# A routed expert kernel on one Trainium2 core: how batch logits are turned, when masks, maxima and first queries come

## The chip, the cores and the metric

The kernel runs on one core of a Trainium2 chip. The metric is the time of one execution on the device, in microseconds (us). Of a kernel's timed runs the median is taken.

## The reference, cut to what matters

Three stages follow each other: windowed attention, a mixture of eight experts in which each token takes its two best, and a gated feed-forward layer.

```python
# attention: 4 batches, 8 heads, 576 tokens, head size 64
scores = scale * np.matmul(q, k.transpose(0, 1, 3, 2))
# heads 0-3: rel in [0, 32); heads 4-7: rel in [0, 128), rel % 4 == 0
scores = np.where(masks[None], scores, -1e9)
attn = softmax(scores)
x = matmul(attn, v)                         # -> 2304 x 512
# experts: E = 8, D = 512, F = 1024
noisy = x @ w_gate + np.log1p(np.exp(x @ w_noise)) * noise
top2 = the two largest of each row, with softmax weights
for e in range(E):                          # only the rows that chose e
    out[mask] += w[mask] * (np.maximum(x[mask] @ w1[e], 0) @ w2[e])
# gated layer, d_ff = 1536
g = x @ w_gate2; out = (g * sigmoid(g) * (x @ w_val)) @ w_out
```

## The kernel before, in words

**Attention** is cut into 24 tiles of 96 queries (six for each batch). Heads 4 to 7 have their tokens put in the order of their residue modulo 4, so that every head sees a short band of 128 keys. The function `attention` writes out steps t = 0 to 26 by hand for each engine. In step t, TensorE (PE) does the scores of tile t (L494), the transposition of the probabilities of tile t-1 (L509, in two halves s = 0 and 1), the transposition of the result x of tile t-2 (L523), the product with the values of tile t-1 (L545, called pv here), and the gate logits of tile t-2 (L559: sixteen numbers a token, eight plain and eight for the noise). Heads 0 to 3 give rows 0 to 15 of `ps_l` (the plain part), and heads 4 to 7, whose tokens are in the other order, rows 32 to 47.

VectorE (DVE) does in step t the sixteen instructions of the masked scores with their row maxima `nmax` (L848), then the division of tile t-1 by its row sums (L864, L866, L870), and the copies of the logits of tile t-2 into `turned` (L880 for the plain part, L882 for the other). ScalarE (ACT) copies the turned probabilities of t-1 (L1089, twice) and the turned x of t-2 (L1095), and then makes the exponentials of tile t (L1078). SyncE (SP) issues the loads of keys, queries and values two tiles ahead, as soon as the scores of tile t are done, and stores x to `xrows`. GpSimd (POOL) loads expert weights into `stage` and splits them in two parts (L1221, L1223).

At the start SP issues, in this order: keys 0, queries 0, the mask of tile 0, keys 1, queries 1, the constants `cfs`, values 0, the masks of tiles 1 to 5 in one transfer, values 1. DVE waits in step 1 for those masks (`masks_in`).

After the sixth tile of a batch (in steps 8, 14 and 20) PE turns the logits of the batch to one row a token: `to_rows` (L476) multiplies `turned`, 48 rows of 640 tokens, by a matrix `K_TWO` that also adds the two halves. DVE adds that to `lp` (`add_rows`, L891). For the last batch this comes in two parts, in step 25 and behind the last step.

Then the **routing** starts: softplus on ACT (L1066, L1068), the noisy logits (L819, L820), the best expert and its one-hot (`pick` L811 to L814, L822), the second best (L823, `pick`, L830), for the "early" thirteen columns of 128 tokens in step 24 (`t == TILES`), and for the five late ones behind the last step. Ranks by PE (L573), then the places of all tokens by DVE, the ids by PE (L581), and POOL gathers rows of x (L1273). `keep_warm` (L466, L471) is matmuls without use of their result.

Then come 43 **expert tiles** (L592 to L594 and others) and six groups of the gated layer (L722 to L724, L756 to L758).

Of the kernel before, what the change touches and what calls it, by code (L numbers as in the profile page):

```python
# [24 lines left out]
ALU = mybir.AluOpType  # L25
ACT = mybir.ActivationFunctionType
AX = mybir.AxisListType
P = 128
# [60 lines left out]
def build(nc, qt, kt, vt, cb, cm, cf, cr, ch, cn, wgn, noise, wexp, wffn, out, xrows, xsort, ysort):  # L89
    ctx = ExitStack()  # L90
    with ctx:
# [33 lines left out]
        nmax = sb("nmax", [QT, HEADS])  # L125
# [4 lines left out]
        ARENA = 10244 + TPB * PAIRS * P // 2  # L130
# [45 lines left out]
        turned = [part(NAT * P, 48) for _ in range(2)]  # L176
        masks = part(TPB * PAIRS * P // 2, QT).bitcast(BF16)
# [3 lines left out]
        soft = part(TT * E).rearrange("p (i e) -> p i e", i=TT)  # L181
        nl = part(TT * E).rearrange("p (i e) -> p i e", i=TT)
        assert at[0] <= 2 * PAIRS * (QT + P)
        work = [part(TT * E).rearrange("p (i e) -> p i e", i=TT) for _ in range(5)]
# [4 lines left out]
        assert at[0] <= ARENA - CB // 2 - 2 * NAT * P - KR - HF // 2 - TT * (E + 16) - TPB * PAIRS * P // 2, at[0]  # L189
# [38 lines left out]
        ps_rows = wide[1][:, 0, 320:320 + 16 * NAT]  # L228

# [13 lines left out]
        gate_in = sem("gate_in")  # L243
        masks_in = sem("masks_in")
# [20 lines left out]
        l_added = sem("l_added")  # L265
        t_cleared = sem("t_cleared")
# [98 lines left out]
        def _(sp):  # L365
# [10 lines left out]
            other_masks = slice(PAIRS * P, TPB * PAIRS * P)  # L376
            load_k(0, 0)
            load_q(0, 0)
            sp.dma_start(masks[:, first_mask], cm[:, first_mask]).then_inc(mask_in, 16)
            load_k(1, 1)  # L380
            load_q(1, 1)
            sp.dma_start(cfs[:], cf).then_inc(const_in, 16)
            load_v(0, 0)
            sp.dma_start(masks[:, other_masks], cm[:, other_masks]).then_inc(masks_in, 16)
            load_v(1, 1)
# [76 lines left out]
        def _(pe):  # L462
# [16 lines left out]

            def step(j, u, j3, c):  # L480
# [46 lines left out]
                if batch_ended(t) is not None:  # L527
                    b = batch_ended(t)
                    pe.wait_ge(t_cleared, 1)
                    pe.wait_ge(l_copied, TPB * (b + 1))  # L530
                    if b > 0:
                        pe.wait_ge(l_added, b)
                    to_rows(b, 0, NAT).then_inc(l_placed, 1)
# [31 lines left out]
            pe.wait_ge(l_copied, TILES)  # L565
            to_rows(BATCH - 1, 2, NAT).then_inc(l_placed, 1)
# [225 lines left out]
        def _(dve):  # L792
# [8 lines left out]
            rows_at, nl2, cand, eq, reach = work  # L801
# [13 lines left out]

            def best(part):

                n = part.stop - part.start
                link(nc.vector.tensor_tensor(nl[:, part], soft[:, part], noise_sb[:, part], ALU.mult))  # L819
                link(nc.vector.tensor_tensor(nl[:, part], nl[:, part], lp[:, part, 0:E], ALU.add))  # L820
# [14 lines left out]
            def step(j, u, j3, c):  # L835
                t = 2 * j + u
                if exists(t):
                    if isinstance(t, int) and t == 1:
                        dve.wait_ge(masks_in, 16)
                    for s in range(2):  # L840
                        dve.wait_ge(scores, 2 * t + s + 1)
                        if exists(t - 2):
                            dve.wait_ge(p_turned, 2 * t - 3 + s)
                        if exists(t - 1):
                            dve.wait_ge(expd, 2 * t - 1 + s)
                        for a in range(PAIRS):
# [38 lines left out]
                if isinstance(t, int) and t == TILES:  # L885
# [16 lines left out]


            add_rows(BATCH - 1)
            dve.wait_ge(r_soft, 4)
            best(late_columns)
# [155 lines left out]
        def _(act):  # L1062
            nc.scalar.preload_act_table_set("natural_log_exp_and_others")
# [6 lines left out]
            def step(j, u, j3, c):  # L1070
                t = 2 * j + u

                def exponentials(s):
                    if exists(t):
                        act.wait_ge(rowmax, 2 * t + s + 1)
                        for h in range(PAIRS * s, PAIRS * (s + 1)):
                            pr = probs[u][:, h, :]
                            e = nc.scalar.activation(pr, pr, ACT.Exp, bias=nmax[:, h:h + 1], scale=-1.0)  # L1078
                        e.then_inc(expd, 1)

                if isinstance(t, int) and t == TILES:
                    act.wait_ge(l_added, BATCH - 1)
                    softplus(slice(0, EARLY))
# [7 lines left out]
                if exists(t - 2):  # L1091
# [5 lines left out]
                exponentials(1)  # L1097
            attention(act, step)
# [329 lines left out]
```

## Time and profile before

| what | value |
|---|---|
| median of three runs | 1133.88 us (1132.68 to 1137.2) |
| the profiled execution, its own time | 1134.33 us |
| its span in the profile | 1132.5 us |
| PE busy | 1116.7 us, 99% |
| PE weight loads | 970.3 us, 86% |
| DVE, ACT, POOL busy | 400.3, 285.8, 477.5 us |

Busy shares are averages over all three stages. The span runs from the first instruction to the last; the execution's own time has 1.83 us more around it. The chain that ended last tells which engine set the end, stretch by stretch.

### The profile page before, as it was taken

What the parts mean: (1) busy time and instruction counts of PE and PEld (TensorE: products, weight loads), DVE (VectorE), ACT (ScalarE), POOL (GpSimd) and SP (SyncE); (2) the same over time, 40 slices, a digit from 0 to 9 for tenths busy, and PEclk for the clock granted to TensorE, in tenths of its full rate; (3) what the DMA queues carried; (4) which work ended last, traced back from release to release, by engine and by line L of the source; (5) the groups of instructions that cost most, each with busy time, mean ns of one, the idle gap of its engine ahead of it and who ended that gap; (6) DMA issues with size and microseconds to landing.
All of it is one profiled execution on the core that took longest, in us unless ns stands there. A gap on an engine that the chain in (4) does not pass through costs nothing.

```text
span 1132.5 us, 19584 instructions
## 1 busy us (share of the span) xinstructions
PE 1116.7 (99%) x6469; PEld 970.3 (86%) x6470; DVE 400.3 (35%) x1063; ACT 285.8 (25%) x627; POOL 477.5 (42%) x331
## 2 busy tenths in 40 slices
PE   8999799999999999999999999999999999999998
PEld 7888688888888888888888889999999999999998
DVE  5777632222222222222222233332423323323222
ACT  6888012112111111211211222221221211211212
POOL 4651275688959292947958238320010200200000
PEclk9999899999999999999999999999999999999999
DMA  8986278777434243433434314020020200200000
GB/s 278 284 269 215 82 224 290 246 241 237 152 93 141 82 133 98 130 102 110 149 97 145 99 43 132 16 84 1 3 81 0 83 0 0 83 0 0 28 1 28
DMA packets 59478, 126.81 MB, mean 112 GB/s; under 512 B 7600, under 2 KB 19472, under 8 KB 59440
## 3 DMA queue, kind: packets, MB, share of 16 engines
q0 software_dynamic: 18128, 63.71, 18.5%
q1 hardware_dynamic: 29504, 41.09, 10.9%
q10 hardware_dynamic: 11808, 21.50, 5.5%
q8 instruction: 24, 0.39, 0.1%
q14 instruction: 14, 0.11, 0.0%
HBM read 93.24 MB, written 33.03 MB: 112 GB/s over the span
## 4 chain that ended last, share of the span: by engine, by line
PE 96%; DVE 1%; DMA 1%; ACT 1%; issue 0%; SPq 0%; ACTq 0%; DVEq 0%
PE bank L592 15%; PE bank L594 14%; PE bank L593 14%; PE wide L722 4%; PE wide L723 4%; PE wide L724 4%; PE bank L723 4%; PE bank L722 4%; PE bank L724 4%; PE wide L756 3%; PE wide L758 3%; PE wide L757 3%; PE wide L545 3%; PE wide L662 2%; PE bank L494 2%; PE wide L509 1%
## 5 line engine op out<-in xcount | busy, mean ns | idle before, releaser
L1221 POOL TENSOR_TENSOR wts<-stage,cfs 128x1024 fp32r<-128x1024 f32 x82 | 156.1, 1903 | 109.1 <-PE bank L594 98.2
L1223 POOL TENSOR_TENSOR wts<-stage,wts 128x1024 fp32r<-128x1024 f32 x82 | 196.8, 2400 | 6.4
L981 DVE TENSOR_TENSOR hid<-wide,hid 128x512 fp32r<-128x512 f32 x86 | 59.5, 692 | 263.7 <-ACT hid L1118 263.7
L592 PE MATMUL bank<-wts,hid 128*128 x344 | 139.3, 405 | 0.5 <-issue 0.5
L1319 POOL DMA_INDIRECT rest<-ysort,posi x36 | 34.6, 962 | 243.8 <-PE bank L705 234.1
L592 PE MATMUL bank<-wts,xin 128*128 x336 | 136.8, 407 | 0.3 <-issue 0.3
L594 PE MATMUL bank<-wts,hid 128*128 x344 | 136.2, 396 | 0.0
L593 PE MATMUL bank<-wts,hid 128*128 x344 | 135.2, 393 | 0.0
L1118 ACT CAST hid<-wide 128x512 fp32r<-128x512 f32 x86 | 50.5, 587 | 331.6 <-PE wide L662 307.6
L594 PE MATMUL bank<-wts,xin 128*128 x336 | 132.4, 394 | 0.0
L593 PE MATMUL bank<-wts,xin 128*128 x336 | 131.8, 392 | 0.0
L989 DVE TENSOR_SCALAR rest<-bank 128x512 f32<-128x512 f32 x86 | 59.4, 691 | 116.0 <-PE bank L594 112.1
L724 PE MATMUL wide<-xin,wts 128*128 128x384 f32 x288 | 97.2, 338 | 0.0
L723 PE MATMUL wide<-xin,wts 128*128 128x384 f32 x288 | 97.2, 337 | 0.0
L722 PE MATMUL wide<-xin,wts 128*128 128x384 f32 x288 | 97.2, 337 | 0.0
L722 PE MATMUL bank<-xin,wts 128*128 128x384 f32 x280 | 94.7, 338 | 0.0
L723 PE MATMUL bank<-xin,wts 128*128 128x384 f32 x280 | 94.7, 338 | 0.0
L724 PE MATMUL bank<-xin,wts 128*128 128x384 f32 x280 | 94.7, 338 | 0.0
L594 PEld LDWEIGHTS bank<-wts,hid 128*128 128x128 f32 x344 | 64.6, 188 | 15.9
L594 PEld LDWEIGHTS bank<-wts,xin 128*128 128x128 f32 x336 | 63.1, 188 | 16.1
L593 PEld LDWEIGHTS bank<-wts,hid 128*128 128x128 f32 x344 | 64.7, 188 | 14.0
L592 PEld LDWEIGHTS bank<-wts,hid 128*128 128x128 f32 x344 | 64.6, 188 | 13.8 <-issue 0.7
(150 smaller groups left out, 1876.4 us busy)
## 6 DMA issues: line engine op xcount, KB each, us to landing
stage<-wexp POOLq DMA_DIRECT2D x64, 512.0 KB, 3.9
ysort<-rest ACTq DMA_DIRECT2D x42, 256.0 KB, 2.1
xsort<-rest SPq DMA_DIRECT2D x40, 256.0 KB, 2.7
rest<-xsort ACTq DMA_DIRECT2D x40, 256.0 KB, 2.7
stage<-wffn POOLq DMA_DIRECT2D x18, 512.0 KB, 3.8
arena<-vt SPq DMA_DIRECT2D x24, 260.0 KB, 4.9
arena<-kt SPq DMA_DIRECT2D x24, 256.0 KB, 3.2
arena<-qt SPq DMA_DIRECT2D x24, 192.0 KB, 4.8
```

Of the source, the lines that this page charges most:

```text
L592: pe.matmul(dst, lhs[:, 0, c, :], w_hi_at, start=first, stop=False)
L593: pe.matmul(dst, lhs[:, 0, c, :], w_lo_at, start=False, stop=False)
L594: return pe.matmul(dst, lhs[:, 1, c, :], w_hi_at, start=False, stop=last)
L722: pe.matmul(dst[:, 0:GN], hi, xin[:, 0, c, :], start=(c == 0), stop=False)
L723: pe.matmul(dst[:, 0:GN], hi, xin[:, 1, c, :], start=False, stop=False)
L724: mm = pe.matmul(dst[:, 0:GN], lo, xin[:, 0, c, :], start=False, stop=(c == DC - 1))
L981: nc.vector.tensor_tensor(hT[:, 1, cs, :], wide[0][:, half, :].rearrange("p (c i) -> p c i", c=4), hT[:, 0, cs, :].bitcast(F32), ALU.subtr ...
L989: nc.vector.tensor_scalar(h_sb[:, 512 * j:512 * (j + 1)], bank[j][:], 0.0, None, ALU.max).then_inc(m_relu, 1)
L1118: nc.scalar.copy(hT[:, 0, 4 * half:4 * half + 4, :], wide[0][:, half, :].rearrange("p (c i) -> p c i", c=4)).then_inc(m_hhi, 1)
L1221: nc.gpsimd.tensor_tensor(hi, stage[u][:], cvec(K_ONE, 1).to_broadcast([P, CH]), ALU.mult).then_inc(w_hi, 1)
L1223: nc.gpsimd.tensor_tensor(lo, stage[u][:], hi.bitcast(F32), ALU.subtract).then_inc(w_lo, 1)
L1319: nc.gpsimd.indirect_dma_start(out=dst[i % GT], out_offset=None, in_=ysort, in_offset=bass.IndirectOffsetOnAxis(ap=posi[:, k, i:i + 1], ax ...
```

## The change

Seven things are changed. (1) The three batches that end in steps 8, 14 and 20 are turned by five transpositions of 48 rows each (`batch_to_rows`), without adding the halves; DVE adds each half to `lp` by itself, one after the other (`add_batch`). The last batch keeps `to_rows`. (2) The masks of tile 1 are loaded alone, those of tiles 2 to 5 last, behind values 1; DVE waits for them in steps 1 and 2. (3) `nmax` has a part for even tiles and one for odd ones, and the masked scores of tile t wait for the exponentials of tile t-2, not t-1. (4) The first queries are issued on ACT's queue. (5) The softplus of the early columns is moved from step 24 to the end of step 20; the noisy logits are made in step 21, the best expert in step 22, and the second best in step 24, ahead of the division of tile 23. (6) In step 23 DVE instead of ACT copies the turned x. (7) ACT instead of DVE copies the plain logits of the last tile. The work arrays of the routing lie in 720 more columns of SBUF.

```diff
-        nmax = sb("nmax", [QT, HEADS])
+        nmax = sb("nmax", [QT, 2, HEADS])
...
+        ps_both = wide[1][:, 0, 272:272 + 48 * NAT]
...
             first_mask = slice(0, PAIRS * P)
-            other_masks = slice(PAIRS * P, TPB * PAIRS * P)
+            second_mask = slice(PAIRS * P, 2 * PAIRS * P)
+            other_masks = slice(2 * PAIRS * P, TPB * PAIRS * P)
             load_k(0, 0)
-            load_q(0, 0)
             sp.dma_start(masks[:, first_mask], cm[:, first_mask]).then_inc(mask_in, 16)
             load_k(1, 1)
             load_q(1, 1)
+            sp.dma_start(masks[:, second_mask], cm[:, second_mask]).then_inc(second_in, 16)
             sp.dma_start(cfs[:], cf).then_inc(const_in, 16)
             load_v(0, 0)
+            load_v(1, 1)
             sp.dma_start(masks[:, other_masks], cm[:, other_masks]).then_inc(masks_in, 16)
-            load_v(1, 1)
...
+            def batch_to_rows(b):
+
+                for k in range(NAT):
+                    mm = pe.transpose(ps_both[:, 48 * k:48 * k + 48], turned[b % 2][:, P * k:P * k + P], ident[0:48, 0:48])
                 return mm
...
-                    to_rows(b, 0, NAT).then_inc(l_placed, 1)
+                    batch_to_rows(b).then_inc(l_placed, 1)
...
+            pe.wait_ge(l_plain, 1)
             to_rows(BATCH - 1, 2, NAT).then_inc(l_placed, 1)
...
-            def best(part):
-
-                n = part.stop - part.start
+            def noisy(part):
+
                 link(nc.vector.tensor_tensor(nl[:, part], soft[:, part], noise_sb[:, part], ALU.mult))
                 link(nc.vector.tensor_tensor(nl[:, part], nl[:, part], lp[:, part, 0:E], ALU.add))
+
+            def best(part):
+
+                n = part.stop - part.start
                 pick(nl, part, 1)
                 link(nc.vector.tensor_tensor(oh1[:, part], cand[:, part], wide_of(small[:, 1, part], n), ALU.is_equal))
+
+            def second_best(part):
+
+                n = part.stop - part.start
                 link(nc.vector.scalar_tensor_tensor(out=nl2[:, part], in0=oh1[:, part], scalar=-3.0e38, in1=nl[:, part],
                                                     op0=ALU.mult, op1=ALU.add))
-
-            def second_best(part):
-
-                n = part.stop - part.start
                 pick(nl2, part, 3)
...
-                    if isinstance(t, int) and t == 1:
+                    if t == 1:
+                        dve.wait_ge(second_in, 16)
+                    if t == 2:
                         dve.wait_ge(masks_in, 16)
                     for s in range(2):
                         dve.wait_ge(scores, 2 * t + s + 1)
                         if exists(t - 2):
                             dve.wait_ge(p_turned, 2 * t - 3 + s)
-                        if exists(t - 1):
-                            dve.wait_ge(expd, 2 * t - 1 + s)
+                        if exists(t - 2):
+                            dve.wait_ge(expd, 2 * t - 3 + s)
...
-                                scale=-HEAD ** -0.5, scalar=3.0e38, op0=ALU.add, op1=ALU.min, accum_out=nmax[:, h:h + 1])
+                                scale=-HEAD ** -0.5, scalar=3.0e38, op0=ALU.add, op1=ALU.min, accum_out=nmax[:, u, h:h + 1])
...
-                if isinstance(t, int) and t == TILES:
+                if t == TILES - 3:
+                    dve.wait_ge(r_const, 64)
+                    dve.wait_ge(r_soft, 2)
+                    noisy(early_columns)
+                if t == TILES - 2:
+                    best(early_columns)
+                if t == TILES - 1:
+                    dve.wait_ge(x_turned, TILES - 2)
+                    nc.vector.tensor_copy(xT_sb, ps_xt[:, 0:DC * QT].rearrange("p (c i) -> p c i", c=DC)).then_inc(x_copied, 1)
+                if t == TILES:
+                    second_best(early_columns)
                     dve.wait_ge(const_in, 16)
                     nc.vector.tensor_copy(ident_r[:], ident).then_inc(eye_copied, 1)
-                    dve.wait_ge(r_const, 64)
-                    dve.wait_ge(r_soft, 2)
-                    best(early_columns)
                 if exists(t - 1):
                     dve.wait_ge(pv, 2 * t)
                     if batch_ended(t) is not None:
-                        add_rows(batch_ended(t))
+                        add_batch(batch_ended(t))
...
-                    nc.vector.tensor_copy(turned[b % 2][0:16, at_col + QT * i:at_col + QT * (i + 1)], ps_l[0:16, 0:QT])
+                    if t - 2 < TILES - 1:
+                        nc.vector.tensor_copy(turned[b % 2][0:16, at_col + QT * i:at_col + QT * (i + 1)], ps_l[0:16, 0:QT])
...
-                    second_best(early_columns)
-
-            def add_rows(b):
+
+            def add_batch(b):
                 dve.wait_ge(l_placed, b + 1)
                 cols = batch_rows(b)[0]
+                halves = ps_both.rearrange("p (i r) -> p i r", i=NAT)
+                link(nc.vector.tensor_tensor(lp[:, cols], lp[:, cols], halves[:, :, 0:16], ALU.add))
+                nc.vector.tensor_tensor(lp[:, cols], lp[:, cols], halves[:, :, 32:48], ALU.add).then_inc(l_added, 1)
+
+            def add_late():
+                cols = batch_rows(BATCH - 1)[0]
+                dve.wait_ge(l_placed, BATCH)
...
+            noisy(late_columns)
...
+            act.dma_start(q_sb[0], qt[0:1].rearrange("o p (a i) -> p (o a) i", a=PAIRS)).then_inc(qk_in[0], 16)
...
-                    act.wait_ge(l_added, BATCH - 1)
-                    softplus(slice(0, EARLY))
...
-                if exists(t - 2):
+                if exists(t - 2) and t != TILES - 1:
...
+                if t == TILES - 4:
+                    act.wait_ge(l_added, BATCH - 1)
+                    softplus(slice(0, EARLY))
+                if t == TILES + 1:
+                    act.wait_ge(logits, TILES)
+                    col = batch_rows(BATCH - 1)[1] + QT * (TPB - 1)
+                    nc.scalar.copy(turned[(BATCH - 1) % 2][0:16, col:col + QT], ps_l[0:16, 0:QT]).then_inc(l_plain, 1)
```

## Rows read from the trace of the kernel before

**Rows 1.** the page: busy times and the chain that ended last.
```profile
PE 1116.7 (99%) x6469; PEld 970.3 (86%) x6470; DVE 400.3 (35%) x1063; ACT 285.8 (25%) x627; POOL 477.5 (42%) x331
...
PE 96%; DVE 1%; DMA 1%; ACT 1%; issue 0%; SPq 0%; ACTq 0%; DVEq 0%
```

**Rows 2.** chain in time order, steps 4 to 8 (start, us, what).
```profile
22.81 1.05 PE bank L494 x16
23.85 0.48 PE wide L509 x4
24.34 0.33 PE bank L523 x4
...
26.98 1.05 PE bank L494 x16
...
32.66 6.95 DMA arena<-qt
...
41.92 1.22 PE wide L476 x10
```

**Rows 3.** waits of PE from 138 us to the end (total, times, longest).
```profile
PE bank L734 <- ACT xin L1158: 1.3, 1, 1.3
```

**Rows 4.** timeline of the start (start, us, engine line, idle before).
```profile
3.88 1.68 PEld L494 LDWEIGHTS bank<-arena 64*96 64x96 f32 x16 [0.41 <-DMA arena<-qt]
...
6.34 0.43 SPq L370 DMA_DIRECT2D arena<-qt  x1
...
11.06 0.29 DVE L848 CUSTOM_DVE_ANT_0 arena<-bank,arena 96x128 f32<-96x128 f32 x1 [3.20 <-DMA arena<-cm]
...
12.98 1.63 PE L494 MATMUL bank<-arena 64*96 64x128 f32 x16 [0.88 <-DVE nmax L848]
...
18.56 0.90 PEld L494 LDWEIGHTS bank<-arena 64*96 64x96 f32 x16 [0.16 <-issue]
```

**Rows 5.** transfers issued 4 to 8 us: KB, us to landing.
```profile
arena<-cm SPq DMA_DIRECT2D x1, 480.0 KB, 7.0
...
arena<-qt SPq DMA_DIRECT2D x1, 192.0 KB, 6.3
```

**Rows 6.** busy us by window, with granted PE clock and DMA share.
```profile
12.00:13.00 1.00, 0.12 (x4) 0.05 (x2) 0.97 (x10) 0.97 (x4) 0.00 (x0) 1.00 1.10 403
...
14.00:15.00 1.00, 1.00 (x9) 0.72 (x7) 0.41 (x3) 0.47 (x2) 0.00 (x0) 0.50 1.04 422
...
36.00:40.00 4.00, 3.84 (x50) 3.25 (x48) 3.16 (x23) 3.50 (x11) 2.86 (x3) 1.00 1.00 347
```

**Rows 7.** timeline of steps 7 and 8; a batch ends in step 8.
```profile
39.66 1.12 PE L494 MATMUL bank<-arena 64*96 64x128 f32 x16 [0.16 <-DMA arena<-qt]
...
44.67 0.24 DVE L891 TENSOR_TENSOR arena<-arena,wide 128x80 f32<-128x80 f32 x1 [2.09 <-PE wide L545]
```

**Rows 8.** timeline of the last steps.
```profile
108.45 0.48 ACT L1095 COPY arena<-bank 128x384 f32<-128x384 f32 x1
...
109.62 0.16 DVE L864 TENSOR_SCALAR rsum<-wide 96x8 f32<-96x8 f32 x1 [0.75 <-PE wide L545]
...
111.27 0.23 DVE L855 CAST ident_r<-cfs 128x128 fp32r<-128x128 f32 x1
...
111.88 0.27 DVE L819 TENSOR_TENSOR arena<-arena 128x104 f32<-128x104 f32 x1 [0.38 <-ACT arena L1068]
...
114.28 0.16 DVE L864 TENSOR_SCALAR rsum<-wide 96x8 f32<-96x8 f32 x1
...
117.45 0.25 DVE L880 COPY arena<-bank 16x96 f32<-16x96 f32 x1
...
118.08 0.74 PEld L476 LDWEIGHTS wide<-cfs,arena 48*128 48x128 f32 x6 [0.47 <-DVE arena L882]
```

**Rows 9.** timeline of the first gather.
```profile
134.30 1.02 POOL L1273 DMA_INDIRECT rest<-xrows,ids  x1 [1.42 <-DVE ids L954]
...
137.65 0.42 PEld L610 LDWEIGHTS bank<-ident_r,rest_r 128*128 128x128 f32 x4
```

More of the change, by code:

```diff
@@ L124, in build @@
         all_stored = sb("all_stored", [P, 1])
-        nmax = sb("nmax", [QT, HEADS])
+        nmax = sb("nmax", [QT, 2, HEADS])
         rsum = sb("rsum", [QT, 2, PAIRS])
         rinv = sb("rinv", [QT, 2, PAIRS])
-        ARENA = 10244 + TPB * PAIRS * P // 2
+        ARENA = 10964 + TPB * PAIRS * P // 2
         early = ExitStack()
@@ L176, in build @@
         turned = [part(NAT * P, 48) for _ in range(2)]
+        soft, nl, nl2, cand, eq = [part(TT * E).rearrange("p (i e) -> p i e", i=TT) for _ in range(5)]
         masks = part(TPB * PAIRS * P // 2, QT).bitcast(BF16)
@@ L180, in build @@
         count = part(TT * P // 2).bitcast(FP16).rearrange("p (b i) -> p b i", i=TT)
-        soft = part(TT * E).rearrange("p (i e) -> p i e", i=TT)
-        nl = part(TT * E).rearrange("p (i e) -> p i e", i=TT)
         assert at[0] <= 2 * PAIRS * (QT + P)
-        work = [part(TT * E).rearrange("p (i e) -> p i e", i=TT) for _ in range(5)]
+        rows_at, reach = [part(TT * E).rearrange("p (i e) -> p i e", i=TT) for _ in range(2)]
         both = part(2 * TT * E).rearrange("p (k i e) -> p k i e", k=2, e=E)
@@ L188, in build @@
         cand_room = part(MT * (E - 1))
-        assert at[0] <= ARENA - CB // 2 - 2 * NAT * P - KR - HF // 2 - TT * (E + 16) - TPB * PAIRS * P // 2, at[0]
+        assert at[0] <= ARENA - CB // 2 - 2 * NAT * P - KR - HF // 2 - TT * (6 * E + 16) - TPB * PAIRS * P // 2, at[0]
         at[0] = 0
@@ L243, in build @@
         gate_in = sem("gate_in")
+        second_in = sem("second_in")
         masks_in = sem("masks_in")
@@ L265, in build @@
         l_added = sem("l_added")
+        l_plain = sem("l_plain")
         t_cleared = sem("t_cleared")
@@ L478, in to_rows @@
                 return mm
+            def batch_to_rows(b):
+                for k in range(NAT):
+                    mm = pe.transpose(ps_both[:, 48 * k:48 * k + 48], turned[b % 2][:, P * k:P * k + P], ident[0:48, 0:48])
+                return mm
             def step(j, u, j3, c):
@@ L799, in link @@
                 dve.wait_ge(rchain, done[0])
-            rows_at, nl2, cand, eq, reach = work
             oh1, oh2 = ohs[:, 0], ohs[:, 1]
@@ L814, in pick @@
                 link(nc.vector.tensor_reduce(small[:, k, part], cand[:, part], AX.X, ALU.max))
+            def noisy(part):
+                link(nc.vector.tensor_tensor(nl[:, part], soft[:, part], noise_sb[:, part], ALU.mult))
+                link(nc.vector.tensor_tensor(nl[:, part], nl[:, part], lp[:, part, 0:E], ALU.add))
             def best(part):
                 n = part.stop - part.start
-                link(nc.vector.tensor_tensor(nl[:, part], soft[:, part], noise_sb[:, part], ALU.mult))
-                link(nc.vector.tensor_tensor(nl[:, part], nl[:, part], lp[:, part, 0:E], ALU.add))
                 pick(nl, part, 1)
                 link(nc.vector.tensor_tensor(oh1[:, part], cand[:, part], wide_of(small[:, 1, part], n), ALU.is_equal))
+            def second_best(part):
+                n = part.stop - part.start
                 link(nc.vector.scalar_tensor_tensor(out=nl2[:, part], in0=oh1[:, part], scalar=-3.0e38, in1=nl[:, part],
                                                     op0=ALU.mult, op1=ALU.add))
-            def second_best(part):
-                n = part.stop - part.start
                 pick(nl2, part, 3)
@@ L884, in step @@
                     copied.then_inc(l_copied, 1)
-                if isinstance(t, int) and t == TILES:
-                    second_best(early_columns)
-            def add_rows(b):
+            def add_batch(b):
                 dve.wait_ge(l_placed, b + 1)
                 cols = batch_rows(b)[0]
+                halves = ps_both.rearrange("p (i r) -> p i r", i=NAT)
[4 more added lines that the diff above has]
+                dve.wait_ge(l_placed, BATCH)
                 nc.vector.tensor_tensor(lp[:, cols], lp[:, cols], ps_rows.rearrange("p (i r) -> p i r", i=NAT),
@@ L901, in _ @@
             attention(dve, step)
-            add_rows(BATCH - 1)
+            add_late()
             dve.wait_ge(r_soft, 4)
+            noisy(late_columns)
             best(late_columns)
@@ L1077, in exponentials @@
                             pr = probs[u][:, h, :]
-                            e = nc.scalar.activation(pr, pr, ACT.Exp, bias=nmax[:, h:h + 1], scale=-1.0)
+                            e = nc.scalar.activation(pr, pr, ACT.Exp, bias=nmax[:, u, h:h + 1], scale=-1.0)
                         e.then_inc(expd, 1)
-                if isinstance(t, int) and t == TILES:
-                    act.wait_ge(l_added, BATCH - 1)
-                    softplus(slice(0, EARLY))
                 if exists(t - 1):
```

## The prediction

> **What bounds the kernel now.** I read the page first. PE is busy 99% of the span, and 96% of the chain that ended last is PE [rows 1]. That is a share over three stages, so the next view was the chain in order of time. In the attention it consists of PE work without gaps: step 4 begins at 22.81 us and step 5 at 26.98, so a step without a batch's end takes 4.17 us, all of it PE [rows 2]. DVE has 0.75 us of each such step left, which it spends waiting for pv (the row at 109.62 is one of them) [rows 8]. Whatever is taken off DVE or ACT there is therefore worth nothing, and whatever is put on DVE is free up to 0.75 us a step. What can pay is PE's own work, and the places where PE waits. The waits from 138 us on are next to none, the longest 1.3 us [rows 3], so time won before 138 us should reach the end: the experts wait for the first gather, issued at 134.30, right behind the ids, and PE begins on it at 137.65 [rows 9]. The change touches three places ahead of that: the start, the batch turns and the last steps with the routing.
>
> **The start.** PE's first scores begin at 3.88 and had waited 0.41 us for the first queries [rows 4]. DVE's masked scores of tile 1 begin only at 11.06, after 3.20 us of waiting for the masks of tiles 1 to 5, which took 7.0 us to land [rows 4, 5]. Their end releases the scores of tile 2 at 12.98, for which PE had been idle 0.88 us [rows 4]. With mask 1 alone, 96 KB and issued behind queries 1, this wait should go: tile 1 is then masked about 2 us earlier. What is late next? The queries of tile 2: issued at 6.34, and 6.3 us to landing [rows 4, 5], so they are there at 12.64. That is only 12.98 - 12.64 = 0.34 us ahead of today's start. The transfers are saturated at that time (DMA share 1.10 in 12 to 13 us [rows 6]), and the same bytes stand ahead of those queries in either order: mask 1 comes ahead, but values 1 and the other masks only change places. So I take 0.34 us. Below, it could be nothing, if the split transfer moves worse and the queries land 0.34 later; above, PE starts up to 0.41 us earlier at 3.88, its scores end so much earlier, and the queries are issued and land so much earlier: 0.75. The masks of tiles 2 to 5 land last, about when values 1 land now (11 to 12 us), before DVE wants them behind the scores of tile 2; no wait there. First queries on ACT's queue: SP keeps its other eight issues and has one slot of 0.43 us less ahead of each [rows 4]; ACT has nothing to do at that time, its table load moves by so much and hides. The Trainium skill (DMA: Bandwidth & Descriptors, "Issuing engines are not separate DMA queues") speaks against more from this edit: transfers issued by several engines share the same DMA engines, and only the issue time is saved. By that rule the queue change gives at most the first 0.41 us and nothing at tile 2.
>
> The clock is the open point. Behind the idle stretch PE's granted clock is at 0.50, the 1.2 GHz level, in 14 to 15 us [rows 6], and step 2 takes 18.56 - 12.98 = 5.58 us [rows 4], 1.41 more than a step at 2.4 GHz. PE will still be idle before tile 2, as the product of tile 0 comes earlier too. I take it that the clock falls again, 0 us won; if it holds, 1.41.
>
> **The queues of step 8.** The chain goes from an issue at 32.66 through 6.95 us of transfer to the scores of tile 8 [rows 2]; PE waited 0.16 us for these queries [rows 7], with DMA share 1.00 [rows 6]. So the loads have just no slack there, and an earlier attention asks for them earlier. A small gain at the start passes; of a large one some is given back.
>
> **The batch turns.** `to_rows` is ten matmul instructions and 1.22 us in the chain [rows 2], three times. A transposition is one instruction instead of two. The nearest rows are four transpositions of x, 0.33 us, and four of probabilities behind the scores, 0.48 us [rows 2]: 0.083 or 0.12 each, with 96 columns moved where here there are 48. Five of them: 0.41 us (the x rows are nearest, as they stand in the middle of PE's stream), at most 0.60, and at least half of 0.41, if the columns set it. Won: 1.22 - 0.41 = 0.81 each, 2.43 in three (1.86 to 3.0). DVE gets a second addition of 0.24 us [rows 7], now behind the first's end. Before, its wait ahead of the addition was 2.09 us [rows 7]; it will be about 1.3. The addition delays the division, and so the transposition of x, for which PE has some tenths left. I take 0, and at worst 0.27 each, 0.8 in all.
>
> **Steps 20 to 24.** The eight instructions from L819 to L823 run from 111.88 to 114.28, 0.30 us each, and the division of tile 23 starts right behind them [rows 8]: they are on the path. Now: softplus at the end of step 20, 0.5 us on ACT, hides in its idle time, as step 20 has a batch turn. Step 21: two instructions, 0.60, inside DVE's 0.75: free. Step 22: five, 1.50; DVE is 0.75 us late. Step 23: the copy of x, which takes ACT 0.48 [rows 8], so 0.5 on DVE; it catches up only 0.25 and is about 0.5 to 0.6 late. PE waits for the late division in steps 23 and 24, but ACT is rid of that copy and starts the last exponentials earlier, so pv of tile 23 ends about where it did. Step 24: DVE was free at 111.27 [rows 8]; now at 111.27 + 0.55 = 111.82. Second best, six instructions, 1.80, and the cast of the identity, 0.3: done at 113.92. The division then starts 0.36 us ahead of 114.28. Last, the plain copy of tile 23, 0.25 us from 117.45 [rows 8], is done by ACT beside DVE's own, ahead of PE's turn at 118.08: 0.25 won. Together 0.6 us. Bounds: if PE's waits in steps 23 and 24 push pv further, minus 1; if the DVE lateness is absorbed, then 1.1 more (0.55 of lateness, and as much from the earlier exponentials): plus 1.7.
>
> `nmax` by parity and the wait for t-2: DVE had not waited for the exponentials in the rows above; 0, and no row excludes a few hundredths of either sign. The moved arrays cost no instruction.
>
> **The sum.** 0.34 + 2.43 + 0.6 = 3.4 us. The profiled execution took 1134.33, so 1130.9 like it; its time is 0.45 above the median of the three runs, so 1130.5 beside that median.
>
> **Rivals.** (a) *The clock holds at the start.* The idle stretch before tile 2 is somewhat shorter. For it: PE idled 0.88 us and only then the clock fell; against: it will still idle most of that. Adds 1.41, less some 0.4 given back at tile 8: 1129.5. The Trainium skill (TensorE: Matmul & The Clock Gate, Part 1) says that the gate's activity check runs freely and doesn't start with the kernel; by that, the same work can meet it either way from one execution to the next.
>
> (b) *The transfers pace the attention.* Then what is won at the start and a part of the batch turns is lost in waits for queries, at tile 8 and at those behind the turns. For it: share 1.00 and 7 us to landing in 36 to 40 us [rows 6, 2]. Against: 0.16 us is the largest such wait behind the start. With the 0.34 gone and one third of the turns: 1.6 + 0.6 = 2.2, so 1131.7.
>
> (c) *DVE takes the path at the end, and the kernel is slower than before.* The price: if its idle time can't be used, 0.6 + 1.5 + 0.5 + 2.1 = 4.7 us come into steps 21 to 24 and 2.4 leave, 2.3 lost. If PE's longer waits there also make the clock fall for a step, 1.41 more, 3.7. Against the other gains of 2.77 that is 0.9 slower: 1134.8. It decides from 2.77 us on. Against it: the 0.75 us of idle time is in every step.
>
> (d) *The change doesn't do what it says at the turns*: transpositions of 48 rows run no faster than the matmuls. Then only 0.9 us is left: 1133.0. Against it: one instruction, not two, in the rows of x.
>
> **How the numbers follow.** The forecast as summed has 0.50, (a) 0.22, (b) 0.13, (c) 0.05, (d) 0.04; 0.06 is left for larger gains, where the end gains its 1.7 and the clock holds (1134.33 - 0.45 - 0.75 - 1.41 - 3.0 - 1.7 = 1127.0). The predicted time is 1130.5. The range goes down to 1127.9, past (a), and up to 1132.9, past (b); about 0.85 of the chance lies in it. What a measurement of this kernel tells from no change is 0.5%, 5.7 us, so faster means below 1128.2 and slower above 1139.5. Faster: the left-over 0.06 and the low tail of (a), 0.12. Slower: 0.02, a part of (c). Within: 0.86.
>
> **What would show each step.** At the start: DVE's first masked scores of tile 1 near 8.8 us instead of 11.06, the scores of tile 2 near 12.6, with a wait for queries ahead of them; the clock in 13 to 17 us. At the turns: five instructions in about 0.4 us in steps 8, 14 and 20, and no new wait of PE for the division. At the end: the division of tile 21 about 0.75 us late behind `best`, and that of tile 23 some 0.4 us earlier against the last scores. From the first gather on everything is shifted by the same time. The prediction is wrong if the queries of tile 2 land well off 12.6 us, if the clock holds, or if the lateness of steps 22 to 24 is more than PE's slack takes.

## The result, and the profile after

The changed kernel takes 1120.93 us, the median of four runs (1120.14 to 1125.6), beside 1135.39 for the kernel before on the same chip (four runs, 1132.68 to 1137.2): a ratio of 0.9887, with a 95% interval of 0.9867 to 0.9906. It is 1.1% faster, by some four times the gain that was forecast, and lies below the range. Later runs of both kernels on another chip gave 0.9891 (h1_after below). The ratios put the gain at 12 to 13 us, a little less than the 14.5 between these two medians. The profiled execution took 1120.8 us, its span 1118.6, against 1134.33 and 1132.5 before. So 13.9 us of span are to be found.

The page shows what [rows 1] showed: PE in the whole span, busy time 14.3 us less with 15 instructions less (three turns of five instructions for ten).

```profile
PE 1102.4 (99%) x6454; PEld 964.9 (86%) x6455; DVE 401.1 (36%) x1066; ACT 285.5 (26%) x627; POOL 477.2 (43%) x331
...
PE 96%; DVE 2%; DMA 1%; issue 1%; ACT 0%; SPq 0%; DVEq 0%; ACTq 0%
```

**The start.** The timeline answers to [rows 4]. DVE masks tile 1 at 9.19, not 11.06, and waits for PE there, no longer for masks. The scores of tile 2 begin at 11.98, those of tile 3 at 16.15. The row at 11.98 has no idle time: PE comes straight from the product of tile 0. In the kernel before it was idle for 0.88 us there.

```profile
4.34 1.52 PE L503 MATMUL bank<-arena 64*96 64x128 f32 x16 [0.38 <-DMA arena<-qt]
...
6.30 0.43 SPq L372 DMA_DIRECT2D arena<-qt  x1
...
9.19 0.29 DVE L862 CUSTOM_DVE_ANT_0 arena<-bank,arena 96x128 f32<-96x128 f32 x1 [1.38 <-PE bank L503]
...
11.98 1.12 PE L503 MATMUL bank<-arena 64*96 64x128 f32 x16
...
16.15 1.12 PE L503 MATMUL bank<-arena 64*96 64x128 f32 x16
```

The queries of tile 2 are issued at the same time as before, but land 5.5 us later and not 6.3. Step 2 is 4.17 us long, a full step at 2.4 GHz: the windows show a granted clock (third number from the end, ahead of DMA share and GB/s) of 1.00 in 14 to 15 us, where [rows 6] have 0.50.

```profile
14.00:15.00 1.00, 1.00 (x12) 0.84 (x11) 1.00 (x10) 0.82 (x3) 0.00 (x0) 1.00 1.01 409
```

**Steps 8, 14 and 20.** PE waits 0.30 us for the queries of tile 8, where it had 0.16 [rows 7], and the scores begin 2.28 us earlier than before (39.66). The batch turn in the chain is five instructions and 0.44 us, for 1.22 in [rows 2]; the first addition of DVE still waits 1.31 us for pv. First the timeline, then the chain in order of time.

```profile
37.38 1.12 PE L503 MATMUL bank<-arena 64*96 64x128 f32 x16 [0.30 <-DMA arena<-qt]
...
41.61 0.24 DVE L912 TENSOR_TENSOR arena<-arena,wide 128x80 f32<-128x80 f32 x1 [1.31 <-PE wide L554]
```

```profile
30.24 7.09 DMA arena<-qt
...
39.63 0.44 PE wide L486 x5
...
112.75 0.78 PE wide L479 x6
```

**The last steps** (answering to [rows 8]). The best expert in step 22 makes the division late and PE waits 0.30 us for it; the copy of x on DVE in step 23 costs PE 0.44 us. But the division of tile 23 starts at 109.12, where it was at 114.28, and both copies of the last logits start together at 112.25.

```profile
102.84 0.36 PEld L532 LDWEIGHTS bank<-cfs,arena 96*128 96x128 f32 x4 [0.30 <-DVE arena L891]
...
105.63 0.51 PE L568 MATMUL bank<-arena,wgate 128*16 128x96 f32 x8 [0.44 <-DVE arena L875]
...
109.12 0.16 DVE L885 TENSOR_SCALAR rsum<-wide 96x8 f32<-96x8 f32 x1
...
112.25 0.23 ACT L1130 COPY arena<-bank 16x96 f32<-16x96 f32 x1 [0.88 <-PE bank L568]
112.25 0.32 DVE L904 COPY arena<-bank 16x96 f32<-16x96 f32 x1 [1.48 <-PE bank L568]
```

**Behind the attention.** The last turn of logits starts 5.33 us earlier than in [rows 8] (118.08, now 112.75), the first turn of an expert tile 5.13 (137.68, now 132.55). By the forecast's own rule everything else is then only shifted. It isn't. The gated layer's first turn stood at 667.70. The first turns of an expert tile and of the gated layer, first of the kernel before:

```profile
137.68 0.53 PE L610 MATMUL bank<-ident_r,rest_r 128*128 128x128 f32 x4
...
667.70 0.46 PE L705 MATMUL bank<-ident_r,rest_r 128*128 128x128 f32 x4
```

Then of the changed kernel:

```profile
132.55 0.54 PE L620 MATMUL bank<-ident_r,rest_r 128*128 128x128 f32 x4
...
656.14 0.46 PE L715 MATMUL bank<-ident_r,rest_r 128*128 128x128 f32 x4
```

The table has the span in its three stretches, cut at these two turns.

| stretch, us | before | after | less |
|---|---|---|---|
| to the first expert turn | 137.68 | 132.55 | 5.13 |
| 43 expert tiles | 530.02 | 523.59 | 6.43 |
| gated layer to the end | 464.80 | 462.46 | 2.34 |

More than half of the gain, 8.8 us, comes in stretches whose instructions the change does not touch, and in which PE waits for next to nothing in either kernel. The turns of h (L662 before, L672 after) come once in each expert tile, so their distance is the tile's time. Before:

```profile
301.90 0.46 PE L662 MATMUL wide<-ident_r,rest_r 128*128 128x128 f32 x4
...
314.17 0.46 PE L662 MATMUL wide<-ident_r,rest_r 128*128 128x128 f32 x4
```

After:

```profile
295.49 0.46 PE L672 MATMUL wide<-ident_r,rest_r 128*128 128x128 f32 x4
307.58 0.46 PE L672 MATMUL wide<-ident_r,rest_r 128*128 128x128 f32 x4
```

12.27 us a tile became 12.10. Each tile has 48 matmuls of 512 columns with their weight loads, and each of them is 0.17 us / 48 = 3.5 ns faster, at a granted clock of 1.00 in both. For 43 tiles that is 7.3 us. One tile early in the stretch gives 0.6 of it back, 13.34 us where it was 12.77.

### The profile page after: what moved, and what is told of

Read it like the earlier page. It is cut to its first block, busy times and chain, and to the rows that moved or that the text cites. A ratio compares the mean times of both kernels' runs of the same rounds, so it can differ in the third digit from the quotient of the medians.

```text
span 1118.6 us, 19559 instructions
## 1 busy us (share of the span) xinstructions
PE 1102.4 (99%) x6454; PEld 964.9 (86%) x6455; DVE 401.1 (36%) x1066; ACT 285.5 (26%) x627; POOL 477.2 (43%) x331
## 4 chain that ended last, share of the span: by engine, by line
PE 96%; DVE 2%; DMA 1%; issue 1%; ACT 0%; SPq 0%; DVEq 0%; ACTq 0%
PE bank L602 15%; PE bank L603 14%; PE bank L604 14%; PE wide L733 5%; PE wide L732 5%; PE wide L734 5%; PE bank L733 4%; PE bank L732 4%; PE bank L734 4%; PE wide L766 3%; PE wide L767 3%; PE wide L768 3%; PE wide L554 3%; PE wide L672 2%; PE bank L503 2%; PE bank L768 1%
## 5 line engine op out<-in xcount | busy, mean ns | idle before, releaser
L604 PEld LDWEIGHTS bank<-wts,hid 128*128 128x128 f32 x344 | 64.6, 188 | 14.6
L602 PEld LDWEIGHTS bank<-wts,hid 128*128 128x128 f32 x344 | 64.6, 188 | 13.7 <-issue 0.7
L602 PEld LDWEIGHTS bank<-wts,xin 128*128 128x128 f32 x336 | 63.1, 188 | 14.2 <-issue 1.2
L604 PEld LDWEIGHTS bank<-wts,xin 128*128 128x128 f32 x336 | 63.1, 188 | 14.2
```

Of the source, the lines that this page charges most:

```text
L602: pe.matmul(dst, lhs[:, 0, c, :], w_hi_at, start=first, stop=False)
L604: return pe.matmul(dst, lhs[:, 1, c, :], w_hi_at, start=False, stop=last)
```

## The experiments

**The theory.** `nmax` has 32 bytes a partition more than before. Whatever is allocated behind it moves by 32 bytes, among it `xin` and `hid`, which hold x and h in two parts each. They are the stationary operands of the expert products, those that a weight load puts into PE ahead of each matmul (they were at bytes 202656 and 214944 of a partition, and are at 202688 and 214976). The weights `wts` are the moving operand there, the one that streams through PE. They are allocated ahead of `nmax` and stay at 18944, a multiple of 256, their slices too. PE's rate would depend on these places. **The rival** is that something in the changed program does it: the state of queues, of the clock, or the order of work that the earlier attention leaves.

**Addresses alone, one way and back.** A spacer that nothing uses, ahead of `rsum` and so behind `nmax`: e1_pad puts it into the kernel before, which gives it the addresses of the changed one; e2_off puts it into the changed kernel, which moves its operands 32 bytes further.

```diff
+        spacer = sb("spacer", [QT, 8])
         rsum = sb("rsum", [QT, 2, PAIRS])
```

e1_pad, expected:

> The kernel before with nothing but 32 bytes a partition left free behind nmax, so that arena, rest, xin and hid start 32 bytes later, where they start in the changed kernel (xin at 202688 and hid at 214976, multiples of 64, instead of 202656 and 214944). Address theory: the matmuls of the experts go from 0.2333 to about 0.2295 us apart (12.28 to 12.10 us a tile), 7 us in 40 tiles and 1 to 2 in the gated layer, so 8 to 9 us faster (ratio 0.992 to 0.993), with the attention as before. Program theory (it is the other instruction stream, or how the loops lie in it, or chance from run to run): ratio 1.000 within 0.001.

e2_off, expected:

> The changed kernel with 32 bytes more free behind nmax, so xin and hid start 32 bytes past a multiple of 64 again. Address theory: 12.28 us a tile again, ratio to the kernel before about 0.995 (only the 5.1 us of attention and routing are left), 8 to 9 us slower than the changed kernel. Program theory: as fast as the changed kernel, 0.987 to 0.989.

The first took 1126.18 us (ratio 0.9916, 0.9891 to 0.994), the second 1127.33 (0.9927, 0.9904 to 0.995). With the spacer the kernel before has tiles of 12.10 us and experts of 523.72, like the changed one:

```profile
301.55 0.46 PE L663 MATMUL wide<-ident_r,rest_r 128*128 128x128 f32 x4
313.65 0.46 PE L663 MATMUL wide<-ident_r,rest_r 128*128 128x128 f32 x4
```

And the changed kernel with it has experts of 530.40, like the kernel before. The rival falls for the expert stretch: its time goes with the addresses, in either program.

**The visible edits, alone.** Added to the kernel before, e3_start has the edits of the start (masks, first queries), e5_masks the masks alone, e6_queue the queue alone, and e4_turns only the batch turns. None moves an allocation. They are the hunks of the diff above.

e3_start, expected:

> The kernel before with the edits of the start alone: mask 1 by itself, values 1 ahead of the other masks, first queries on ACT's queue. If the start's gain comes from the mask's wait and from the clock that then holds: scores of tile 2 near 12.0 instead of 12.98, tile 3 near 16.15 instead of 18.56, and 2.3 us less in all (ratio 0.998). Rival, transfers take it back by tile 8: tile 3 as said, but under 1 us left at the end.

e5_masks, expected:

> The kernel before with the masks' edit alone, first queries still on SP. If the masks make the start's gain: scores of tile 2 near 12.1, as with both edits. If the queue had a part in it: later by up to 0.4.

e6_queue, expected:

> The kernel before with the first queries on ACT's queue alone. Tile 1 still waits for the masks of tiles 1 to 5, so the scores of tile 2 come near 13, and the time is that of before (ratio 1.000). If the queue edit makes the start's gain: scores of tile 2 near 12.4.

e4_turns, expected:

> The kernel before with the batch turns alone done by transposition and two additions. Five instructions in 0.44 us instead of ten in 1.22: 2.3 us less (ratio 0.998) if no wait takes its place. Rival, DVE's second addition delays the division and with it PE: 1.5 us or less.

| kernel | us (runs) | ratio, interval | first expert turn | experts |
|---|---|---|---|---|
| e3_start | 1133.42 (12) | 0.9984 (0.997 to 0.9997) | 135.34 | 529.78 |
| e5_masks | 1134.24 (10) | 1.0001 (0.999 to 1.0011) | 141.52 | 529.73 |
| e6_queue | 1133.7 (10) | 0.9993 (0.9982 to 1.0003) | 135.82 | 530.02 |
| e4_turns | 1131.41 (12) | 0.9971 (0.9955 to 0.9986) | 134.51 | 530.60 |

Each ratio here and below is to the kernel before on the same chip, whose medians were 1133.86 to 1134.45 us. The turns are worth 0.3%, some 3.3 us by the times and 2.3 by their rows; the start some 1.8, with both of its edits (0.3 to 3.4 by the interval). In e5_masks the masks' wait is gone but the queries of tile 2 landed 7.5 us after their issue, later than in the kernel before:

```profile
13.92 2.02 PE L497 MATMUL bank<-arena 64*96 64x128 f32 x16 [1.82 <-DMA arena<-qt]
```

In e6_queue the masks of tiles 1 to 5, in one transfer still, took 6.3 us, and DVE began on tile 1 at 9.85:

```profile
9.85 0.29 DVE L847 CUSTOM_DVE_ANT_0 arena<-bank,arena 96x128 f32<-96x128 f32 x1 [1.98 <-DMA arena<-cm]
...
12.04 1.12 PE L493 MATMUL bank<-arena 64*96 64x128 f32 x16
```

So how long one transfer takes there varies between programs and executions by more than the edits save. In the profiles of all programs the queries of tile 2 landed 4.3 to 7.5 us after their issue. The scores of tile 2 began between 12.59 and 13.82 us in eight profiles with the old start (middle 13.27) and between 11.94 and 13.31 in seven with both edits (middle 12.46).

The clock varies too. With the old start it fell behind tile 2 in four profiles (before, e1_pad, f4_end, g2_pad96) and held in four (e4_turns, f1_hid, f2_xin, g1_pad64). It fell with the masks' edit alone (e5_masks) and held with the queue's alone (e6_queue); with both it held in all seven profiles. PE's idle time ahead of tile 2 does not settle it: 0.88 us came before a fall in the kernel before, 1.42 before none in f1_hid. A fall can last longer than the one step of [rows 6]. In g2_pad96 the clock is at 0.50 still in 20 to 22 us:

```profile
20.00:22.00 2.00, 2.00 (x20) 1.68 (x16) 1.06 (x3) 0.15 (x1) 1.68 (x3) 0.50 0.73 156
```

From the scores of tile 2 to the first expert turn, programs with the old turns and the old end need 123.2 to 123.8 us where it held (e3_start, f1_hid, g1_pad64, e6_queue), 124.7 in before and e1_pad, and 128.0 and 127.6 in g2_pad96 and e5_masks. (In f2_xin, with 124.7, it fell only at 116 us.) So a fall costs 1.5 to 4.8 us, and the late first expert turn of e5_masks is mostly that.

The mean granted clock of an execution says how often. It stays a little below 1 in all of them, as the clock is at 0.50 for some us in the routing in every profile. Of 17 profiled executions the ten with 0.996 or more had no fall behind tile 2; of the seven below it five had one there and two fell later (e4_turns, f2_xin). With both start edits 41 of 48 executions have 0.996 or more. The kernel before has it in 51 of 94, the masks alone in 2 of 10, the queue alone in 8 of 10. So the two edits together make a fall rarer, and the masks alone do not. Among such executions e3_start takes 1133.33 us (10) and the kernel before on its chip 1132.97 (11): no gain of the start shows in them, while e4_turns keeps 2.15 us. That speaks for the clock as the main part of the start's gain. Why the edits have this effect, and the share of each, stays open.

**Which of the two operands.** f1_hid leaves `xin` in its place in the kernel before and moves `hid` by 32 bytes; f2_xin moves `xin` by 32 and `hid` by 64.

```diff
+        spacer = sb("spacer", [P, 8])
         hid = sb("hid", [P, 2 * HC * P], F32R)
```

f1_hid, expected:

> The kernel before with 32 free bytes between xin and hid: hid alone starts at a multiple of 64 (214976), xin stays at 202656. hid holds the stationary operand of the second layer of each expert (24 of a tile's 48 large matmuls) and of the gated layer's last product. If each operand's own start counts: half of the tile's 0.175 us, 12.19 us a tile, 3.5 us of the experts, ratio about 0.996. Rival, one of the two makes the whole difference: 12.10 or 12.28 us a tile.

f2_xin, expected:

> The kernel before with 32 free bytes ahead of xin and 32 behind it: xin alone starts at a multiple of 64 (202688), hid at 215008. If each operand's own start counts: the other half, 12.19 us a tile, ratio about 0.996. Rival as for hid alone: all or nothing.

Tiles take 12.19 us in both, between 12.27 and 12.10: each of the two arrays has its half. But the forecast ratio of 0.996 for both holds only at the edge of the first one's interval and misses the second. Their times are apart, 1127.07 (0.9945, 0.9926 to 0.9964) and 1132.82 (1.0, 0.9984 to 1.0016), and that comes from the gated layer, 461.17 and 466.80 us.

**Further away.** f3_far gives the changed kernel a spacer of 64 bytes, f5_128 one of 192, which brings both arrays to a multiple of 256 bytes and to one of 128. g1_pad64 and g2_pad96 give the kernel before 64 and 96.

f3_far, expected:

> The changed kernel with 64 more bytes free ahead of the arena: xin and hid at 202752 and 215040, multiples of 128 instead of 64. If multiples of 64 suffice: the same time as the changed kernel, ratio 0.988. If larger multiples help further: below 12.10 us a tile and faster than the changed kernel. It is also the control for moving everything without leaving the multiple of 64.

f5_128, expected:

> The changed kernel with 192 more free bytes ahead of the arena: xin at 202880 and hid at 215168, multiples of 128 but not of 256. A tile of an expert took 12.10 us at odd multiples of 64 and 12.04 at 202752 and 215040, which are multiples of 512. If multiples of 128 are what counts: 12.04 here; if 512, 12.10.

g1_pad64, expected:

> The kernel before with 64 free bytes behind nmax: xin at 202720 and hid at 215008, still 32 bytes off a multiple of 64. If the experts go by the start within 64 bytes: 12.28 us a tile, as before. The gated layer took 461.6 us in two kernels with these addresses and 464.8 in three with those of before: if it goes by the address too, 461.6 here and ratio 0.997; if by the program, 464.8 and ratio 1.000.

g2_pad96, expected:

> The kernel before with 96 free bytes behind nmax, nothing else: xin and hid at 202752 and 215040, the distance to the weights a multiple of 256 instead of 96 bytes short of one. If the distance decides: 12.04 us a tile instead of 12.28, 9.4 us in the experts and about 2 in the gated layer, ratio 0.990. Rival, part of the experts' time goes with the changed program: 12.10 or more.

| kernel | xin, hid past a multiple of 256 | us | ratio, interval | tile | experts | gated |
|---|---|---|---|---|---|---|
| before | 160, 160 | 1135.39 | | 12.27 | 530.02 | 464.80 |
| f1_hid | 160, 192 | 1127.07 | 0.9945 (0.9926 to 0.9964) | 12.19 | 527.07 | 461.17 |
| f2_xin | 192, 224 | 1132.82 | 1.0 (0.9984 to 1.0016) | 12.19 | 526.98 | 466.80 |
| e1_pad | 192, 192 | 1126.18 | 0.9916 (0.9891 to 0.994) | 12.10 | 523.72 | 464.29 |
| after | 192, 192 | 1120.93 | 0.9887 (0.9867 to 0.9906) | 12.10 | 523.59 | 462.46 |
| g1_pad64 | 224, 224 | 1130.65 | 0.9976 (0.9965 to 0.9987) | 12.28 | 530.98 | 461.57 |
| e2_off | 224, 224 | 1127.33 | 0.9927 (0.9904 to 0.995) | 12.26 | 530.40 | 461.55 |
| g2_pad96 | 0, 0 | 1121.69 | 0.9894 (0.9875 to 0.9913) | 12.04 | 522.38 | 461.85 |
| f3_far | 0, 0 | 1118.95 | 0.9873 (0.9847 to 0.99) | 12.05 | 522.87 | 461.79 |
| f5_128 | 128, 128 | 1131.02 | 0.9979 (0.9969 to 0.9989) | 12.27 | 530.76 | 466.08 |

The kernel before with 96 bytes that nobody uses is as fast as the changed one. And the changed kernel 192 bytes off has lost all but 0.2%, though its first expert turn is at 132.06. That is neither of the two values expected for f5_128: 128 bytes past a multiple of 256 is as slow as before. A multiple of 256 is the best; the turns of h in g2_pad96:

```profile
304.92 0.46 PE L663 MATMUL wide<-ident_r,rest_r 128*128 128x128 f32 x4
...
316.96 0.46 PE L663 MATMUL wide<-ident_r,rest_r 128*128 128x128 f32 x4
```

Faster tiles meet another limit. In g2_pad96 and f3_far PE waits once, 2.3 and 2.1 us, for weights that POOL has not yet split, where the kernel before has no such wait. So 0.23 us a tile, 9.9 in 43, shows as 7.6 and 7.2 in the experts.

**The end alone.** f4_end is the changed kernel with start and turns undone and a spacer of 32 bytes.

> The changed kernel with the start and the batch turns as before and 32 bytes off a multiple of 64, so that only the end of the attention (row maxima per parity, early maxima, the copies between DVE and ACT) differs from before. By the traces the last turn of logits comes about 0.6 us earlier: ratio 0.9995, PE held up by DVE in steps 23 and 24. Also open: the gated layer takes 464.8 us in the kernel before and 462.5 in the changed one, at either address; if that goes with this part's program, it is 462 here and the ratio 0.997, else 464.8.

1129.31 us, a ratio of 0.9959 (0.9945 to 0.9973), so 4.6 us. Of them 3.2 are the gated layer's (461.61 for 464.80), which g1_pad64, at the same addresses with no edit, has as well; its ratio is 0.9976, 2.7 us. Some 1 to 2 us are left for the end. The intervals of the two ratios reach 1.6 and 1.2 us to either side, so neither the forecast's 0.6 nor nothing at all can be told from that.

**The rate of the matmuls by itself.** m1_offsets and m2_sweep leave out the whole computation. They run stretches of matmuls of 128 x 512 fp32r like those of an expert tile, and only the operands' starts differ (m2_sweep has stretches of 384 columns too). Each was executed once.

m1_offsets, expected:

> Leaves the whole computation out: 72 matmuls of 512 columns in fp32r in each of eleven stretches, the stationary operand 0, 32, 64, 96 bytes past a multiple of 128, first with the moving operand at such a multiple, then 32 bytes past it, then 16 bytes for the stationary one, then 0 again; no other engine works meanwhile. If the start of the stationary operand costs by itself (its load is not wholly hidden): 0.229 us apart at 0 and 64, 0.233 at 32 and 96, whatever the moving operand does. Rival, the cost needs the other engines' traffic or the moving operand: no difference between 0 and 32 here, or one that goes with the moving operand.

m2_sweep, expected:

> Leaves the whole computation out: 48 matmuls in each stretch, the start of the stationary operand minus that of the moving one from -256 to 480 bytes in steps of 32 with 512 columns, then from -128 to 128 with 384 columns. If the distance modulo 512 decides, as the kernels say (0 best, -64 next, -96, -32 and +128 slow): 0.229 at 0, a little more at -64, 0.236 at most others, the same at -256 and +256. Rival, distance modulo 128: fast at every multiple of 128, which the kernel moved by 192 bytes speaks against.

In m1_offsets, 72 matmuls took 16.5 us where both operands start 0 or both 32 bytes past a multiple of 128 (L131, L156, L176), and 16.9 or 17.0 in the seven stretches where the stationary start lies -32, 16, 32, 64 or 96 bytes from the moving one. So the expected cost of the stationary operand by itself is not there: it is the distance of the two starts that counts, not how each is aligned. By line, instructions and busy us, then mean ns:

```profile
L136 PE MATMUL bank<-mov,sta 128*128 128x512 f32 x72 | 17.0, 395 | 0.0
...
L156 PE MATMUL bank<-mov,sta 128*128 128x512 f32 x72 | 16.5, 389 | 0.0
```

m2_sweep moves the stationary start in steps of 32 bytes, 48 matmuls a stretch. The rows are the stretches of -96, -64, -32, 0 and 32 bytes; the difference of two starts is a stretch's time.

```profile
74.30 11.37 PE L156 MATMUL bank<-mov,sta 128*128 128x512 f32 x48
85.50 11.16 PE L161 MATMUL bank<-mov,sta 128*128 128x512 f32 x48
96.50 11.36 PE L166 MATMUL bank<-mov,sta 128*128 128x512 f32 x48
107.69 11.05 PE L171 MATMUL bank<-mov,sta 128*128 128x512 f32 x48
118.58 11.35 PE L176 MATMUL bank<-mov,sta 128*128 128x512 f32 x48
```

A matmul takes (107.69 - 96.50) / 48 = 233 ns at -32, 229 at -64, 233 at -96 and (118.58 - 107.69) / 48 = 227 at 0. The other stretches repeat this with a period of 256 bytes, not the 512 expected: 227 at -256 and 256, 229 at 192 and 448, 232 to 234 elsewhere. The kernels fit in order: -96 before, -64 after, 0 in f3_far and g2_pad96, and 12.27, 12.10 and 12.04 us a tile. In size they show a little less, 0.17 and 0.23 us a tile where 48 matmuls of the sweep differ by 0.20 and 0.31.

**Again, for the split and the best.** h1_after is the changed kernel once more, h2_best is f3_far once more.

> The changed kernel again, beside the next one on the same chip: 12.10 us a tile and a ratio of 0.988.

> The changed kernel with 64 more free bytes, distance 0 instead of -64: by the tile times 2.4 us faster in the experts than the changed kernel, ratio 0.986.

They took 1122.75 us (0.9891, 0.9873 to 0.9909) and 1118.09 (0.9858, 0.984 to 0.9877) on one chip: 64 bytes more make the changed kernel another 4.7 us faster than it was. The gated layer of h1_after takes 464.39, not the 462.46 of the first profile. In that one two of four groups took about 76.24 us and two about 76.75, here all 76.73. So of the result's 2.34 us in the gated layer some 1.9 come and go between executions.

## Why the prediction was wrong

**The step that failed** is the term "the moved arrays cost no instruction", costed at nothing, with "from the first gather on everything is shifted by the same time". No instruction was added there, but `nmax` by parity moved the stationary operands of 2064 matmuls (43 tiles of 48) by 32 bytes against the weights. That was worth 6.4 us in the experts, shown by e1_pad and e2_off in both directions, and by m2_sweep for the matmul alone. The gated layer's 2.34 belong to the addresses only in part. None of the rivals on record had it either: all kept the stretches behind 138 us as they were.

**The start, 0.34.** Tile 2's scores began 1.00 us earlier, at 11.98, tile 3's 2.41. The masks' wait went as forecast, and DVE masked tile 1 at 9.19 (8.8 forecast). What was late next was not the transfer at 12.64, which landed 0.8 us sooner, but PE itself, without idle time. Across the programs the queries of tile 2 took 4.3 to 7.5 us, so the forecast's 6.3 was one draw, and so is the 1.00 us of this pair; by the middle of the profiles it is 0.8. The clock held, as rival (a) had it, with its 1.41. It held in half of the profiles with the old start too. That is what the Trainium skill (TensorE: Matmul & The Clock Gate, Part 1) says of the same work meeting the check either way. But it was not all luck: by the mean clocks it holds more often with both edits, and the forecast of 0 for it was too low.

**Queue order.** Alone the queue edit gave 0.9993 (0.9982 to 1.0003), the masks 1.0001 (0.999 to 1.0011). Neither is told from nothing or from the first 0.41 us. The rule of the Trainium skill on issuing engines (DMA: Bandwidth & Descriptors, "Issuing engines are not separate DMA queues"), that only issue time is saved, agrees with that as far as the interval goes.

**Tile 8.** PE waits 0.30 us for its queries, and 2.28 of 2.41 us pass. Rival (b), that transfers pace the attention, is out in this profile.

**The turns, 2.43.** 0.44 us for 1.22, three times 0.78, so 2.35. DVE's second addition hides: ahead of the first it waits 1.31 us, as forecast, and the whole of step 8 is 0.77 us shorter.

**The end, 0.6.** 5.33 - 2.28 - 2.35 = 0.70 in the profiled pair. The working was right in kind: step 22 makes DVE late and PE waits 0.30, the copy in step 23 costs PE 0.44, and the early second best and the parallel copy pay that back. The 0.70 is a remainder, though, and f4_end could not confirm it. Rival (c) did not come.

So the steps that deal with the edited work sum to 5.3 us with the clock held, 3.9 with it down, beside 3.4 forecast. The other 8.8 us were outside the forecast's picture, though 1.9 of them (the gated layer's) did not come again in h1_after.

**Open.** Why the distance of two operands modulo 256 bytes should matter to PE was not shown. The gated layer's groups take between 76.03 and 77.05 us with the addresses, and with `hid` it goes like the experts' half, but there `xin` is the moving operand, at 384 columns, and the sweep at that width (173 to 177 ns; 174.0 at 0 and 173.3 at 32) does not order the kernels. Nor is it shown why the same kernel has groups of 76.23 and 76.73 us.

## What to carry to other kernels

A change that enlarges a tensor by some bytes moves everything allocated behind it, and with it can change the rate of the matmuls that use it. Before a gain or loss is put down to an edit, cut the span into stages: where a stage gains that has no edited instruction and no wait, give the kernel before the same addresses with a spacer. In a kernel that PE bounds with fp32r matmuls of 512 columns, try stationary and moving operands a multiple of 256 bytes apart; here that is worth 2.8% of such a matmul against the distance of the kernel before, and 64 bytes of spacer gave the fastest version of this study. At 384 columns 0 was not the best distance. And compare the mean granted clock of the executions before a difference of 0.1% or 0.2% is put down to an edit.

## What the runs showed of the hardware

- The rate of back-to-back fp32r matmuls of 128 x 512, each with its weight load, depends on the distance of the two operands' starts (stationary minus moving) modulo 256 bytes: 227 ns at 0, 229 at -64, 232 to 234 at all other multiples of 32 (m2_sweep). An odd multiple of 128 is among the slow ones.
- The same start of the kernel had the clock at 2.4 GHz in half of its profiles and at 1.2 in the others. Where it fell, a step took 5.58 us for 4.17, and the fall cost 1.5 to 4.8 us in all.
- A load of 192 KB with a DMA share near 1 took 4.3 to 7.5 us in different programs.
- A transposition of 48 rows of 128 is 0.09 us of PE; five took 0.44, where the ten fp32 matmul instructions for the same blocks took 1.22.
